# Sets of 256 tokens with a second value bank and later out products, and other places for six loads in the queue

### What is the reference?

```python
def _attn_ref(r, k, v, w, u):            # r, k, v, w: [4, 8, 768, 48]
    for t in range(S):
        kt, vt, rt, wt = (k[:, :, t], v[:, :, t], r[:, :, t], w[:, :, t])
        cur = np.einsum('bhd,bhe->bhde', u[None] * kt, vt)
        y[:, :, t] = np.einsum('bhd,bhde->bhe', rt, state + cur)
        state = wt[:, :, :, None] * state + np.einsum('bhd,bhe->bhde', kt, vt)

def _moe_ref(x, w_gate, w_val, w_out):   # x [3072, 384], w_gate and w_val [384, 1536]
    gate = 1.0 / (1.0 + np.exp(-(x @ w_gate)))
    val = x @ w_val
    return gate * val @ w_out            # [3072, 384]

def _moe2_ref(x, w_in, w_out):           # w_in [384, 2048]
    h = x @ w_in
    g = np.where(h > 0.0, h, np.exp(np.minimum(h, 0.0)) - 1.0)
    return g @ w_out

# out = _moe2_ref(_moe_ref(attention as [3072, 384]))
```

### Which lines change?

In the two halved sets the value product of group j goes to one of two PSUM banks by turns (the bank comes free because the three accumulators now share two banks), `sig` and `h` have two places of 256 columns, `hh` and `hl` four, and the out product of group j follows the value product of group j + 2 instead of j + 1. ScalarE makes the high part of group j - 1 after the sigmoid of group j; VectorE makes the low part of group j + 1 at the out step of group j. Value products wait for the product of two groups before. In the sync engine's queue, half 2's loads of w, r, k (six) and v (two) no longer stand together between W1's pieces 23 and 24, but singly behind pieces 10, 11, 13, 14, 18, 19, 25 and 26; the loads of w, r and k have a wait each instead of three waits ahead of all. Sets of 512 tokens keep their order.

```diff
-    GROUPS = []
+    def halved(m):
+        return len(SETS[m][1]) == 1
+
+    GROUPS = [[], []]
     for j in range(F1):
-        GROUPS += [("g", j), ("v", j)] + ([("o", j - 1)] if 1 <= j < F1 - 1 else [])
-    THIRDS = [[("d", m, *group, i) for group in GROUPS for i in range(3)] for m in range(NS)]
+        GROUPS[0] += [("g", j), ("v", j)] + ([("o", j - 1)] if 1 <= j < F1 - 1 else [])
+        GROUPS[1] += [("g", j), ("v", j)] + ([("o", j - 2)] if j >= 2 else [])
+    THIRDS = [[("d", m, *group, i) for group in GROUPS[halved(m)] for i in range(3)] for m in range(NS)]
...
+        def turn(m, j):
+            return slice((j % 2) * TH, (j % 2 + 1) * TH) if halved(m) else cols(m)
+
+        def parts_of(x, m, j):
+            return x[:, j % 4 // 2, turn(m, j)] if halved(m) else x[:, j % 2, cols(m)]
+
+        def val(m, j):
+            return ps[:, ACC + 2 if halved(m) and j % 2 else VAL, cols(m)]
+
+        def acc(m, c):
+            return ps[:, ACC + c // 2, c % 2 * TH:(c % 2 + 1) * TH] if halved(m) else ps[:, ACC + c, cols(m)]
...
+            def load_nat(q, x, b):
+                n, hf = q // HALF, q % HALF
+                if q > 0 and b == 0:
+                    if x == 2:
+                        sp.wait_ge(s_att, count("a", q - 1, "Tk", 1))
+                    elif x == 0:
+                        sp.wait_ge(p_diag, 2 * q - 1)
+                    else:
+                        sp.wait_ge(p_shift, q)
...
             move_y(0)
-            load_w1(NR1 + ONCE, 2 * N1 // 3)
-            load_half(2)
-            load_v(2)
-            load_w1(2 * N1 // 3, N1)
+            BETWEEN = {10: (2, 0), 11: (2, 1), 18: (0, 0), 19: (0, 1), 25: (1, 0), 26: (1, 1)}
+            for x in range(NR1 + ONCE, N1):
+                load_w1(x, x + 1)
+                if x in BETWEEN:
+                    load_nat(2, *BETWEEN[x])
+                elif x in (13, 14):
+                    load_v(2, [x - 13])
             load_shift(2)
...
# TensorE
-                        if j > 0:
-                            pe.wait_ge(d_h if val else a_sig, F1 * m + j)
+                        if kind == "g" and j > 0:
+                            pe.wait_ge(a_sig, F1 * m + j)
+                        elif halved(m) and j > 1:
+                            pe.wait_ge(d_h, F1 * m + j - 1)
+                        elif not halved(m) and j > 0:
+                            pe.wait_ge(d_h, F1 * m + j)
...
-                        last = mm(ps[:, ACC + i, t], down_w(a, j, i), hp[b][:, j % 2, t],
-                                  start=(j == 0 and at == 0), stop=(j == F1 - 1 and at == 2))
+                        last = mm(acc(m, i), down_w(a, j, i), parts_of(hp[b], m, j),
+                                  start=(j == 0 and at == 0 and not (halved(m) and i == 1)), stop=(j == F1 - 1 and at == 2),
+                                  skip_group_check=True)
...
# ScalarE, layer1
+                    if halved(m) and j > 1:
+                        act.wait_ge(d_h, F1 * m + j - 1)
-                    nc.scalar.activation(sig[:, t], ps[:, GATE, t], ACT.Sigmoid).then_inc(a_sig, 1)
-                elif kind == "v":
-                    act.wait_ge(d_h, F1 * m + j + 1)
-                    copy(hh[:, j % 2, t], h[:, t]).then_inc(a_hi, 1)
+                    nc.scalar.activation(sig[:, turn(m, j)], ps[:, GATE, t], ACT.Sigmoid).then_inc(a_sig, 1)
+                    if halved(m) and j > 0:
+                        high_part(m, j - 1)
+                elif kind == "v" and (not halved(m) or j == F1 - 1):
+                    high_part(m, j)
...
# VectorE, layer1
-                    if j > 0:
+                    if halved(m) and j > 1:
+                        dve.wait_ge(d_lo, F1 * m + j - 1)
+                    elif not halved(m) and j > 0:
                         dve.wait_ge(d_lo, F1 * m + j)
-                    tt(h[:, t], sig[:, t], ps[:, VAL, t], ALU.mult).then_inc(d_h, 1)
+                    tt(h[:, turn(m, j)], sig[:, turn(m, j)], val(m, j), ALU.mult).then_inc(d_h, 1)
...
-                elif kind == "g" and j == 1:
-                    low_part(F1 * m + 1, 0, t)
+                elif kind == "g" and j == 1 and not halved(m):
+                    low_part1(m, 0)
                 elif kind == "o" and j + 1 < F1 - 1:
-                    low_part(F1 * m + j + 2, j + 1, t)
+                    low_part1(m, j + 1)
+                    if halved(m) and j + 2 == F1 - 1:
+                        low_part1(m, j + 2)
```

More of the change, by code:

```diff
@@ L336, in _ @@
         def _(sp):
-            def load_half(q):
[L338 to L344, removed]
+            def load_nat(q, x, b):
[7 more added lines that the diff above has]
+                        sp.wait_ge(p_shift, q)
+                dst = nat[:, x, b * PR:(b + 1) * PR, :].rearrange("p g (e d) -> p (g e) d", e=2)[:, :, 0:D]
+                sp.dma_start(dst, (r, k, w)[x][hf * U + b, :, n * P:(n + 1) * P, :].rearrange("h t d -> t h d")
+                             ).then_inc(nat_loaded[x], 16)
+            def load_half(q):
+                for x in (2, 0, 1):
                     for b in range(U):
-                        dst = nat[:, x, b * PR:(b + 1) * PR, :].rearrange("p g (e d) -> p (g e) d", e=2)[:, :, 0:D]
-                        sp.dma_start(dst, src[hf * U + b, :, n * P:(n + 1) * P, :].rearrange("h t d -> t h d")
-                                     ).then_inc(nat_loaded[x], 16)
+                        load_nat(q, x, b)
             def load_shift(q):
@@ L359, in load_shift, with load_v @@
                                  ).then_inc(shift_loaded, 16)
-            def load_v(q):
+            def load_v(q, batches=range(U)):
                 n, hf = q // HALF, q % HALF
@@ L365, in load_v @@
                     sp.wait_ge(s_att, count("a", q - HALF, "S", 1))
-                for b in range(U):
+                for b in batches:
                     dst = V[:, hf, b * PR:(b + 1) * PR, :, :].rearrange("p g e d -> p (g e) d")
@@ L655, in layer1 @@
                 if kind == "g" or kind == "v":
-                    val = int(kind == "v")
+                    second = int(kind == "v")
                     if i == 0:
                         if m == 0:
-                            pe.wait_ge(d_wlo, 3 * j + 1 + val)
-                        if j > 0:
-                            pe.wait_ge(d_h if val else a_sig, F1 * m + j)
+                            pe.wait_ge(d_wlo, 3 * j + 1 + second)
+                        if kind == "g" and j > 0:
[4 more added lines that the diff above has]
+                            pe.wait_ge(d_h, F1 * m + j)
                     a, b = PASSES[i]
@@ L666, in layer1 @@
                             pe.wait_ge((a_xhi, d_xlo)[i], KC * m + c + 1)
-                        last = mm(ps[:, VAL if val else GATE, t], gate_w(a, val, j, c), xp[b][:, c, t],
+                        last = mm(val(m, j) if second else ps[:, GATE, t], gate_w(a, second, j, c), xp[b][:, c, t],
                                   start=(i == 0 and c == 0), stop=(i == 2 and c == KC - 1))
                     if i == 2:
-                        last.then_inc(s_v if val else s_g, 1)
+                        last.then_inc(s_v if second else s_g, 1)
                 else:
@@ L787, in split_y, with high_part @@
                     copy(xh[:, c, t], xs[:, c, t]).then_inc(a_xhi, 1)
+            def high_part(m, j):
+                act.wait_ge(d_h, F1 * m + j + 1)
+                copy(parts_of(hh, m, j), h[:, turn(m, j)]).then_inc(a_hi, 1)
             def layer1(m, kind, j, third):
@@ L796, in layer1 @@
                         act.wait_ge(d_wlo, NR1 + 2)
-                    nc.scalar.activation(sig[:, t], ps[:, GATE, t], ACT.Sigmoid).then_inc(a_sig, 1)
-                elif kind == "v":
-                    act.wait_ge(d_h, F1 * m + j + 1)
-                    copy(hh[:, j % 2, t], h[:, t]).then_inc(a_hi, 1)
-                elif j == F1 - 1:
+                    if halved(m) and j > 1:
[5 more added lines that the diff above has]
+                    high_part(m, j)
+                elif kind == "o" and j == F1 - 1:
                     act.wait_ge(s_o, F1 * (m + 1))
@@ L807, in layer1 @@
                     for c in range(KC):
-                        copy(x2[:, c, t], ps[:, ACC + c, t]).then_inc(a_x2, 1)
+                        copy(x2[:, c, t], acc(m, c)).then_inc(a_x2, 1)
             def split_w1(x):
@@ L999, in split_y, with low_part, low_part1 @@
                     tt(xl[:, c, t], xs[:, c, t], f32(xh[:, c, t]), ALU.subtract).then_inc(d_xlo, 1)
-            def low_part(value, j, t=slice(0, TOK)):
+            def low_part(value, j):
                 dve.wait_ge(a_hi, value)
-                tt(hl[:, j % 2, t], h[:, t], f32(hh[:, j % 2, t]), ALU.subtract).then_inc(d_lo, 1)
+                tt(hl[:, j % 2, :], h[:], f32(hh[:, j % 2, :]), ALU.subtract).then_inc(d_lo, 1)
+            def low_part1(m, j):
+                dve.wait_ge(a_hi, F1 * m + j + 1)
```

(22 more changed lines are left out.)

### What does the profiler show before the change?

How to read it: one execution, slowest core, us unless ns; L and a number is a source line. 1 busy time by engine, 2 the same in 40 slices (tenths; PEclk the granted TensorE clock), 3 DMA queues, 4 the chain that set the end, 5 groups by cost and what they waited for, 6 DMA issues and landing times.

```text
span 1112.5 us, 19887 instructions
## 1 busy us (share of the span) xinstructions
PE 1060.0 (95%) x8060; PEld 918.4 (83%) x8060; DVE 627.6 (56%) x908; ACT 479.5 (43%) x887; POOL 242.7 (22%) x254
## 2 busy tenths in 40 slices
PE   4777799999999999999999999999999999999998
PEld 3676788878878887878787888799899999999998
DVE  7785878686657857685768333454334343343433
ACT  2634344533444334434443333554545454454543
POOL 8231354343425342433344000000000000000000
PEclk7788899999999999999999999999999999999999
DMA  7636504224050405030500042110101010010000
GB/s 128 98 79 145 94 5 66 48 36 69 3 90 6 69 5 93 5 65 5 93 5 1 23 144 66 50 65 1 57 1 57 1 57 1 1 57 1 29 1 29
DMA packets 146650, 51.42 MB, mean 46 GB/s; under 512 B 116352, under 2 KB 144256, under 8 KB 146560
## 3 DMA queue, kind: packets, MB, share of 16 engines
q1 hardware_dynamic: 146560, 50.16, 22.3%
HBM read 39.52 MB, written 9.44 MB: 44 GB/s over the span
## 4 chain that ended last, share of the span: by engine, by line
PE 84%; DVE 6%; ACT 2%; issue 2%; SPq 2%; DMA 0%; POOL 0%; DVEq 0%; POOLq 0%; ACTq 0%
PE ps L667 25%; PE ps L701 18%; PE ps L693 17%; PE ps L677 12%; PE ps L610 5%; PE ps L595 3%; PE ps L630 2%; PE ps L637 2%; DVE RKW L891 1%; PE ps L616 1%; DVE A L942 1%; DVE WS L1024 1%; DVE hl L1003 1%; DVE work L1014 1%; PE ps L645 1%
## 5 line engine op out<-in xcount | busy, mean ns | idle before, releaser
L667 PE MATMUL ps<-xh,WS 128*128 128x512 f32 (+1 forms) x1008 | 254.4, 371 | 9.7 <-DVE work L1014 6.6
L722 ACT ACTIVATE hh<-work 128x512 fp32r<-128x512 f32 (+1 forms) x180 | 108.6, 603 | 281.3 <-DVE work L1014 199.3
L667 PEld LDWEIGHTS ps<-xh,WS 128*128 128x128 f32 x1008 | 172.9, 191 | 38.4 <-issue 8.5
L701 PE MATMUL ps<-WS,hh 128*128 128x384 f32 x768 | 195.6, 336 | 0.6 <-DVE hl L1003 0.6
L1003 DVE TENSOR_TENSOR hl<-work,hh 128x512 fp32r<-128x512 f32 (+1 forms) x180 | 128.0, 711 | 96.7 <-ACT hh L722 96.2
L677 PE MATMUL ps<-hh,WS 128*128 128x512 f32 (+1 forms) x504 | 162.9, 377 | 11.7 <-DVE hl L1003 11.6
L693 PE MATMUL ps<-xh,WS 128*128 128x512 f32 x576 | 161.5, 392 | 0.0
L1041 DVE SCALAR_TENSOR_TENSOR work<-work,ps 128x512 f32<-128x512 f32 x96 | 66.0, 688 | 165.4 <-ACT work L839 165.4
L524 POOL TENSOR_TENSOR RKW<-RKW,WL 128x256 f32<-128x256 f32 x144 | 121.7, 863 | 168.7 <-PE ps L610 136.6
L701 PEld LDWEIGHTS ps<-WS,hh 128*128 128x128 f32 x768 | 139.8, 188 | 8.1 <-DVE hl L1003 1.1
L667 PE MATMUL ps<-xl,WS 128*128 128x512 f32 (+1 forms) x504 | 133.6, 373 | 1.0 <-DVE xl L999 1.0
(11 more groups left out here) (71 smaller groups left out, 1211.1 us busy)
## 6 DMA issues: line engine op xcount, KB each, us to landing
nat<-in_w_dram SPq DMA_DIRECT2D x24, 192.0 KB, 3.8
nat<-in_r_dram SPq DMA_DIRECT2D x24, 192.0 KB, 4.9
nat<-in_k_dram SPq DMA_DIRECT2D x24, 192.0 KB, 5.2
V<-in_v_dram SPq DMA_DIRECT2D x24, 192.0 KB, 4.9
x_scratch<-work SPq DMA_DIRECT2D x12, 384.0 KB, 3.3
nat<-x_scratch SPq DMA_DIRECT2D x6, 768.0 KB, 6.1
out_dram<-A SPq DMA_DIRECT2D x5, 768.0 KB, 4.3
RKW<-in_moe_w_in_dram SPq DMA_DIRECT2D x16, 192.0 KB, 2.6
```

What stands on the lines that cost most here:

```text
L667: last = mm(ps[:, VAL if val else GATE, t], gate_w(a, val, j, c), xp[b][:, c, t], start=(i == 0 and c == 0), stop=(i == 2 and c == KC - 1))
L701: last = mm(ps[:, ACC2 + b, 0:HD], hp[ap][:, j % 2, b * P:(b + 1) * P], down2_w(wp, j), start=(j == 0 and i == 0), stop=(j == F2 - 1 and i ...
L722: return nc.scalar.activation(o, i, ACT.Copy)
```

### What were the times without the change?

| | us |
|---|---|
| median of 3 runs | 1114.23 (1113.88 to 1114.31) |
| the profiled execution | 1114.2 |
| its span, first to last instruction | 1112.5 |
| TensorE matmul busy (PE) | 1060.0 (95%) |
| weight loads busy (PEld) | 918.4 (83%) |
| VectorE busy (DVE) | 627.6 (56%) |
| ScalarE busy (ACT) | 479.5 (43%) |
| GpSimd busy (POOL) | 242.7 (22%) |

### What happened to the run time?

Run time went down by 1.5%.

| | before | changed | ratio (95% interval) |
|---|---|---|---|
| median, first comparison | 1114.27 us (4 runs) | 1096.68 us (1094.48 to 1100.96, 4 runs) | 0.9846 (0.9820 to 0.9872) |
| median, second comparison | 1114.88 us (7 runs) | 1097.62 us (1097.31 to 1103.38, 4 runs) | 0.9844 (0.9799 to 0.9888) |
| profiled execution, its span | 1114.2, 1112.5 | 1096.69, 1094.9 | |

The account below looks back on a forecast made before the run. TensorE was taken to bound the kernel (1060.0 of 1112.5 us busy). About 9 of 17 us of waits plus 2 of the clock's 5 gave 1114.2 - 11 = 1103 us, 1096 to 1110 in 8 of 10 cases.

Parts of the forecast that it names:

- The clock's share: In the two 256-token sets, matmuls run at the lower clock after idle gaps; 2 us of the clock's 5 kept as gain.
- this excess: Extra matmul time at the lower clock after TensorE's idle gaps, estimated at 4 to 6 us.
- the stated range: Whole kernel's time: 1096 to 1110 us in 8 of 10 cases.
- Part of the gain turns into waits of the attention's levels: In the two sets, a faster TensorE meets the levels' operands sooner; about 9 of the 17 us kept.
- the 17 us of waits: TensorE, 46 to 170 us: value products waiting for VectorE's product, 6.6 us, and out products for the low part, 10.4.
- the waits that the forecast counted: Value products' waits for VectorE's product and out products' waits for the low part, 17 us together.
- those that it expected to grow: Waits of the attention's steps, most of the other 9 of 26 idle us; part of the gain turns into them.
- The second value bank: With a second place for h, it lets TensorE run a group ahead of VectorE; value products' waits were 6.6 us.
- the longest wait, 5.5 us: Out product's wait for the low part; second cause half 2's eight loads before W1, most removed by single loads.
- The slower way that the forecast named: Single loads delay W1 and ScalarE's later high part delays the chain, TensorE waiting each group: 1118 us; slower 0.06.

### Why the gain was larger than forecast

**Main cause.** In the two sets of 256 tokens the out product of a group was ordered one group behind its value product, and TensorE often reached it before VectorE, busy with the attention's levels and W1's splits, had made its operand. With the out product two groups behind and the second value bank, and the loads left as before, the two sets took 155.1 us in place of 164.5. Moving half 2's eight loads singly between W1's pieces, with all else as before, gave 159.5. The parts add up to the 150.3 and 150.6 us of the whole change: 14 us less. Within the first part the out product's place counts most: added to the moved loads, with one value bank, it took the sets from 159.5 to 152.3 and 153.7 us. So of the 14 us about 6.5 are its work, 5 the loads', and 2.5 the second bank's.

**How it works is shown only in part.** With both banks and the moved loads, but the out product back behind the next group, the sets took 159.4 us. From there to the whole change TensorE's idle time fell by 6.3 us and its busy time by 2.8. Of the idle time, waits for the low part, which the new place was aimed at, account for 3.2 us (13.9 to 10.7), and waits of the attention's steps for 3.6 (8.9 to 5.3). That they shrink with the new order is measured; why is open. In set 1, whose idle time fell from 7.3 to 2.8 us, the low part's waits gave only 1.3 us (2.0 to 0.7).

**The clock's share was sized too small.** The forecast was 11 us: 9 of idle time and 2 of a clock that falls after an idle gap. Measured over the two sets, idle time fell by 9.5 us (20.2 + 7.3 to 15.1 + 2.8) and the busy time of the same matmuls by 4.7 us, at a granted clock that rose from 0.86 to 0.89 in set 0 and from 0.98 to 1.00 in set 1; a second pair of profiles gives 9.8 and 4.0. The forecast had put this excess at 4 to 6 us for the whole and then kept 2; nearly all of it came. The measured 1096.7 us lie just inside the stated range, which began at 1096.

**Three microseconds were not foreseen, and nothing shows that they belong to the change.** In the profiles compared, set 0 began at 45.71 us before and 42.67 after. The kernel before, profiled again, began it at 42.57. About 1.5 us of that hang on whether GpSimd's first element product begins between two of VectorE's level operations (then they take 3.33 us in place of 1.83) or beside a masked copy that it doesn't lengthen; its third product makes 1.3 us in the same way (3.16 in place of 1.88). The run times fit that: across all comparisons the kernel before had medians of 1112.2 to 1114.9 us, and all 28 runs of it and all 8 of the changed kernel have medians of 1113.7 and 1097.4 us, 16.3 apart. Whether the change makes the early start more frequent, these few runs can't show.

**"Part of the gain turns into waits of the attention's levels" was the wrong step.** The forecast kept about half of the 17 us of waits, for this reason. In set 0 and set 1 together TensorE's waits for `h` and the low part fell from 17.4 us (8.8 + 2.0 + 6.6) to 10.7. What was left was not handed to the levels: TensorE's waits in the attention's steps fell too, from 8.4 to 5.3 us, though one of the rest, 2.9 us for GpSimd, is new in set 0. It stayed a wait of out products for the low part, up to 4.3 us long. It is VectorE itself that is late there: two level operations of 0.69 us each took 3.50 us together, a masked copy 2.59, and only then came `h` and its low part. With GpSimd's products beside them cut short the levels took 1.93 and the wait 2.60 us. That the idle time still fell by 9.5 us, near the 9 forecast, is therefore partly luck: 6.7 us came from the waits that the forecast counted, 3.1 from those that it expected to grow, 1.5 from two small ones, and new waits, for a W1 split above all, took back 1.8.

**The second value bank was credited with too much.** The forecast named it first. Two banks and two places without the later out product took 159.4 us for both sets, no less than the loads' new places alone. With the later out product and one bank the sets took 152.3 and 153.7 us. The whole change took 150.3 and 150.6. So the bank is worth about 2.5 us, and only behind the later out product.

**The loads: right, but given back in part.** The forecast put the longest wait, 5.5 us, down to half 2's loads standing together ahead of a W1 piece. With the loads moved and nothing else, it is gone, and set 0 fell by 4.6 us; a wait of 1.37 us for `h` rose to 3.70 at the same time, because TensorE now came earlier to a VectorE that was no faster. With all but the loads changed, a wait of 4.82 us for that piece's split is back. The slower way that the forecast named, in which single loads make W1 late in each group, did not show: a single load kept the next part of W1 back by 0.5 us, at most 1.2, where eight together kept it back by 8.3, and TensorE waited once for a split, 1.5 us.

### What carries over to other kernels?

When a producer engine works through a mixed list of jobs, measure its worst lag, not its mean: the distance between a product and its consumer must cover the longest run of other work ahead of it, here about 6 us (two level operations of 3.50 together and a masked copy of 2.59), while a second bank moves the wait from one consumer to the next if the distance stays. A batch of loads ahead of a stream that feeds piece by piece costs its whole issue time, so put them between the pieces singly. Compare stage by stage from marks inside the trace (here the stores of two sets) before a difference is credited to a change; start and end may have been drawn.

### What did the runs show of the hardware?

**VectorE and GpSimd lengthen each other.** A level operation of VectorE with two SBUF operands takes 0.69 us alone; two of them beside a GpSimd product of 128x768 took 3.33 and 3.50 us. That product took 2.26 us beside them and 1.81 beside a masked copy. VectorE's masked copy, which reads its data from PSUM, took 2.64 us beside the same product and 2.62 without. The Trainium skill, page "SBUF — State Buffer", section "Who interferes with whom", says that `tensor_tensor` has no 2-port mode, but with both inputs in SBUF contends with GpSimd's reads; that the engine which comes second blocks fully it says of VectorE's 2-port modes. The trace agrees with the first: an excess of 1.6 us goes when the product is cut. A full block is not shown by these rows, though 1.5 to 2.1 us of excess beside a product of 2.3 us is near it.

**The matmul rate has a second value that the granted clock doesn't show.** In five of the fourteen profiles everything behind set 1 took 908.3 to 908.4 us, in the others 901.9 to 902.3, for the kernel before and the changed one alike. The page's line of the up products (count | busy, mean ns | idle before), first before, then before profiled again:

```profile
L693 PE MATMUL ps<-xh,WS 128*128 128x512 f32 x576 | 161.5, 392 | 0.0
```

```profile
L693 PE MATMUL ps<-xh,WS 128*128 128x512 f32 x576 | 163.3, 396 | 0.0
```

In both the granted clock is 1.00 there, and from 750 to 1050 us 1521 and 1496 matmuls ran, 1.6% fewer. What sets it stays open.

**A full clock at the start buys nothing where TensorE waits for others.** Set 0 began at 42.67 us with a granted clock of 1.00 from 16 to 42 us and at 42.58 with 0.61.
